# Eight output steps in every attention tile, ahead of the third transposes, and a common tile of three passes a part

**Trace summary.** The page is one execution under the profiler, slowest core; times in us unless marked ns, Lnnn a source line. Parts: engine busy times, 40 slices in busy tenths (PEclk is TensorE's granted clock), DMA queues, the critical chain, the costliest instruction groups (busy, mean ns, idle before and its releaser), DMA issues.

```text
span 1232.0 us, 20089 instructions
## 1 busy us (share of the span) xinstructions
PE 1222.2 (99%) x7649; PEld 1127.6 (92%) x7649; DVE 810.5 (66%) x1722; ACT 589.2 (48%) x1228; POOL 663.3 (54%) x547
## 2 busy tenths in 40 slices
PE   8999999999999999999999999999999999999999
PEld 7999999999999899999989989999998998998998
DVE  7999999986877236776476375375375376476444
ACT  7999999844444244444353243243243243243221
POOL 6688888728976485554254254264264254254220
DMA  6777777401111421222221221221221221222112
GB/s 169 114 122 120 128 121 121 96 18 35 53 52 52 137 87 35 85 69 68 57 83 52 68 86 52 69 86 52 69 86 52 69 79 59 69 69 69 52 35 94
DMA packets 98832, 95.26 MB, mean 77 GB/s; under 512 B 14512, under 2 KB 73200, under 8 KB 98736
## 3 DMA queue, kind: packets, MB, share of 16 engines
q1 hardware_dynamic: 98416, 93.63, 30.8%
q10 hardware_dynamic: 320, 0.34, 0.1%
HBM read 88.47 MB, written 2.40 MB: 74 GB/s over the span
## 4 chain that ended last, share of the span: by engine, by line
PE 93%; ACT 5%; issue 1%; DVE 0%; DMA 0%; ACTq 0%
PE bank L1330 15%; PE bank L1332 14%; PE bank L1331 14%; PE bank L1572 11%; PE bank L1573 11%; PE bank L1574 11%; PE bank L1210 5%; PE bank L1183 4%; PE bank L1223 3%; PE bank L1224 3%; ACT probs L1686 2%; ACT pT_hi L1600 2%; PE bank L1296 1%; PE bank L1298 1%; PE bank L1297 1%; ACT k_st L1625 1%
## 5 line engine op out<-in xcount | busy, mean ns | idle before, releaser
L2275 DVE TENSOR_TENSOR c<-bank,c 128x256 f32<-128x256 f32 (+1 forms) x448 | 197.3, 456 | 281.8 <-PE bank L1332 275.3
L1114 POOL TENSOR_TENSOR w_lo<-w_raw,w_hi 128x512 fp32r<-128x512 f32 x128 | 163.7, 1300 | 287.9 <-ACT w_hi L1600 287.9
L1573 PE MATMUL bank<-w_lo,h_hi 128*128 128x512 f32 x578 | 225.2, 390 | 0.0
L1572 PE MATMUL bank<-w_hi,h_hi 128*128 128x512 f32 x578 | 225.1, 390 | 0.0
L1574 PE MATMUL bank<-w_hi,h_lo 128*128 128x512 f32 x578 | 224.4, 388 | 0.0
L1885 ACT ACTIVATE h_hi<-c 128x256 fp32r<-128x256 f32 (+1 forms) x256 | 112.5, 445 | 160.4 <-DVE c L2275 160.1
L1574 PEld LDWEIGHTS bank<-w_hi,h_lo 128*128 128x128 f32 x578 | 108.5, 188 | 22.9
L1600 ACT ACTIVATE c<-bank 128x256 f32<-128x256 f32 (+1 forms) x64 | 26.3, 410 | 214.9 <-PE bank L1332 214.9
L1572 PEld LDWEIGHTS bank<-w_hi,h_hi 128*128 128x128 f32 x578 | 108.6, 188 | 20.8
L1573 PEld LDWEIGHTS bank<-w_lo,h_hi 128*128 128x128 f32 x578 | 108.6, 188 | 20.0
L2038 DVE TENSOR_REDUCE part_min<-bank 128x1 f32<-128x288 f32 (+2 forms) x216 | 108.6, 552 | 21.1 <-PE bank L1224 19.5
(11 more groups left out here) (224 smaller groups left out, 3192.3 us busy)
## 6 DMA issues: line engine op xcount, KB each, us to landing
w_raw<-in_moe_w SPq DMA_DIRECT2D x64, 512.0 KB, 3.6
w_raw<-in_moe_w SPq DMA_DIRECT2D x64, 256.0 KB, 3.1
q_raw<-in_q SPq DMA_DIRECT2D x30, 288.0 KB, 4.8
k_raw<-in_k SPq DMA_DIRECT2D x30, 288.0 KB, 9.1
v_raw<-in_v SPq DMA_DIRECT2D x16, 288.0 KB
wo_raw<-in_moe_w_out SPq DMA_DIRECT2D x12, 384.0 KB, 3.4
gv_raw<-in_moe_w_gate SPq DMA_DIRECT2D x12, 256.0 KB, 3.0
gv_raw<-in_moe_w_val SPq DMA_DIRECT2D x12, 256.0 KB, 3.4
```

Of the source, the lines that this page charges most:

```text
L1114: ins = nc.gpsimd.tensor_tensor(w2_lo[:, u % 2, c], w2_raw[:, c], f32(w2_hi[:, u % 2, c]), ALU.subtract)
L1572: nc.tensor.matmul(dst, hh, wh, start=(first and c == 0), stop=False)
L1573: nc.tensor.matmul(dst, hh, wl, start=False, stop=False)
L2275: nc.vector.tensor_tensor(dst[:, 0:w], bank[:, (u + b) % 3, 0:w], other[:, 0:w], ALU.add).then_inc(done, 1)
```

**Starting point.**

| | before |
|---|---|
| median of 3 runs | 1233.84 us (1233.33 to 1233.89) |
| the profiled execution's own time | 1233.8 us |
| its span in the profile | 1232.0 us |
| granted TensorE clock | 1.00 |
| TensorE (PE) busy over the span | 1222.2 us, 99% |
| VectorE (DVE) busy | 810.5 us, 66% |
| ScalarE (ACT) busy | 589.2 us, 48% |
| GpSimd (POOL) busy | 663.3 us, 54% |
| 133 to 170 us, busy of 37.0: PE, DVE, ACT, POOL | 36.56, 34.06, 33.67, 31.22 us |

**Task.**

```python
# q, k, v: (2, 8, 1152, 64)
q_pool = q.reshape(B, H, S // 2, 2, D).mean(axis=3)          # 576 queries
scores = scale * np.matmul(q_pool, k.transpose(0, 1, 3, 2))  # 576 x 1152
scores = scores - np.max(scores, axis=-1, keepdims=True)
attn = np.exp(scores)
attn = attn / (np.sum(attn, axis=-1, keepdims=True) + 1e-09)
return np.matmul(attn, v)
```

**Change tried.** AV_STEPS becomes 8, so that each slot from the fifth tile on has eight steps. In a slot they come between the second and the third part of the transposes. The two halves of a head's output use banks 6 and 7 in turn, and the third transposes always use bank 5. The heads of a pair keep their high and low parts in opposite halves of the partitions, so that the low query parts of both heads share one tensor; a new tensor k_both holds the high key parts of both heads, copied by two DMAs a pair, and the common tile of pairs 1 to 7 takes three passes a part. In pair 0 it still takes four. GpSimd does the split of the second head's values earlier, between two key pieces. Cut to its core:

```diff
-AV_STEPS = (9, 9, 9, 9, 6, 6, 6, 9, 9)
+AV_STEPS = 8
...
             q_hi = pair("q_hi", [PARTS, QT * PARTS], F32R)
-            q_lo = pair("q_lo", [PARTS, QT * PARTS], F32R)
+            q_lo, = allocate(s, [("q_lo", [PARTS, 2 * QLEN], F32R)])
             v_st = pair("v_st", [PARTS, KCH, PARTS], F32R)
...
             o_all = allocate(s, [(f"o_all{n}", [PARTS, QLEN], F32) for n in range(ORING)])
-            o_other, r_rows, part_min, nmax, den, rcol, split_scale = allocate(s, [
+            o_other, r_rows, part_min, nmax, den, rcol, split_scale, k_both = allocate(s, [
                 ("o_other", [PARTS, QLEN], F32),
...
                 ("rcol", [PARTS, 2, QT], F32),
-                ("split_scale", [PARTS, 2], F32)])
+                ("split_scale", [PARTS, 4], F32),
+                ("k_both", [PARTS, SEQ], F32R)])
...
+        def k_scale(h):
+            return split_scale[:, 2 * (h % 2):2 * (h % 2) + 1]
+        def q_scale(h):
+            return split_scale[:, 2 * (h % 2) + 1:2 * (h % 2) + 2]
+        def q_lo_of(a, rows):
+            return q_lo[rows_of(rows), a * QLEN:(a + 1) * QLEN]
...
         def q_there(h):
-            return q_lo_done[h > 0], h if h else len(FIRST_QPIECES)
+            return q_lo_done[h > 0], h if h else len(FIRST_QPIECES) + 1
...
         def fill_bank(g, j):
-            if j < 2:
-                return 3 + j
-            return 5 + g % 2 if g < PAIR * NHEAD // 2 - 1 else 5
+            return 3 + j
...
-        def o_bank(h, u):
-            return 6 if known(h, NHEAD - 1) and u == 0 else 7
+        def o_bank(u):
+            return 6 + u
...
+            def load_both(p):
+                h = 2 * p
+                sp.wait_ge(k_hi_done, 2 * (h + 1))
+                sp.wait_ge(s_ready, 3 * (PAIR * (p - 1) + COMMON + 1))
+                for a in range(2):
+                    rows = rows_of(1 - a)
+                    sp.dma_start(f32(k_both[rows]), f32(k_st[(h + a) % KRING][rows])).then_inc(both_loaded, 16)
...
                 if h < LAST:
+                    load_both(p + 1)
                     sp.wait_ge(v_split, h + 2)
...
                 a = h % 2
-                at = (rows_of(1), q_cols(a))
+                rows = 1 - a
                 pool.wait_ge(*((q_hi_done, h + 1) if h < 2 else (q_hi_late_done, h - 1)))
-                nc.gpsimd.tensor_tensor(q_lo[a][at], q_sum[a][rows_of(1)], f32(q_hi[a][at]),
+                if h == 1:
+                    at = (rows_of(rows), slice(0, DIM))
+                    nc.gpsimd.tensor_tensor(k_both[rows_of(rows), PARTS + DIM:2 * PARTS], q_sum[a][at],
+                                            f32(q_hi[a][rows_of(rows), DIM:2 * DIM]), ALU.subtract)
+                nc.gpsimd.tensor_tensor(q_lo_of(a, rows), q_sum[a][rows_of(rows)], f32(q_hi[a][rows_of(rows), q_cols(a)]),
                                         ALU.subtract).then_inc(q_lo_done[1], 1)
...
                 if p >= 1:
+                    pool.wait_ge(*((v_split, h) if p == 1 else (x_done, p - 1)))
                     split_k(h + 1)
...
                     split_second_k(1)
+                    pool.wait_ge(*k_there(1, 2))
                 split_v(h, 0)
...
                     sum_q(h + 2)
-                    split_k(h + 2)
+                    split_k(h + 2, (0,))
+                    split_v(h + 1, 1)
+                    split_k(h + 2, (1,))
                     sum_q(h + 3)
...
                     gv_chunk0()
-                split_v(h + 1, 1)
+                    split_v(h + 1, 1)
                 if p >= 1:
...
-                    own_bank = h == NHEAD - 1 and u == 0
-                    pe.wait_ge(p_lo_done, 3 * (PAIR * (h // 2) + AV_TILES[a][u]) - (0 if own_bank else 1))
-                    if h == NHEAD - 1 and u == 1:
+                    pe.wait_ge(p_lo_done, 3 * (PAIR * (h // 2) + AV_TILES[a][u]) - 1)
+                    if h == NHEAD - 1 and u == 0:
+                        pe.wait_ge(tail_shifted, 1)
+                    elif h == NHEAD - 1:
                         pe.wait_ge(o_copied, 2 * h)
-                    elif h == LAST and u == 1:
-                        pe.wait_ge(tail_shifted, 1)
-                    elif (h >= 1 or u == 1) and h < NHEAD - 1:
-                        pe.wait_ge(o_copied, 2 * h + u)
+                    elif h >= 1:
+                        pe.wait_ge(o_copied, 2 * h + u - 1)
                 if c == KEYS[2] // PARTS and not lo:
...
                 src = (pT_lo if lo else pT_hi)
-                mm = nc.tensor.matmul(bank[:, o_bank(h, u), 0:QHALF], v_st[a][:, c], src[:, a, c, u * QHALF:(u + 1) * QHALF],
+                mm = nc.tensor.matmul(bank[:, o_bank(u), 0:QHALF], v_st[a][:, c], src[:, a, c, u * QHALF:(u + 1) * QHALF],
                                       start=(i == 0), stop=(i == 2 * KCH - 1))
...
             def score(pair, i, j):
-                heads = (0, 1) if i == COMMON else (int(i > COMMON),)
-                for a in heads:
+                keys = slice(SCORE_KEYS[j], SCORE_KEYS[j + 1])
+                low = slice(i * PARTS, (i + 1) * PARTS)
+                def high(a, start):
                     t = i - COMMON * a
-                    qs = slice(t * PARTS, (t + 1) * PARTS)
-                    ks = k_st[(2 * pair + a) % KRING][:, SCORE_KEYS[j]:SCORE_KEYS[j + 1]]
-                    nc.tensor.matmul(scores(j), q_hi[a][:, qs], ks, start=(a == heads[0]), stop=False)
-                    mm = nc.tensor.matmul(scores(j), q_lo[a][:, qs], ks, start=False, stop=(a == heads[-1]))
+                    ks = k_st[(2 * pair + a) % KRING][:, keys]
+                    nc.tensor.matmul(scores(j), q_hi[a][:, t * PARTS:(t + 1) * PARTS], ks, start=start, stop=False)
+                    return ks
+                if i != COMMON:
+                    ks = high(int(i > COMMON), True)
+                    mm = nc.tensor.matmul(scores(j), q_lo[:, low], ks, start=False, stop=True)
+                elif pair == 0:
+                    ks = high(0, True)
+                    nc.tensor.matmul(scores(j), k_both[:, 0:PARTS], ks, start=False, stop=False)
+                    ks = high(1, False)
+                    mm = nc.tensor.matmul(scores(j), k_both[:, PARTS:2 * PARTS], ks, start=False, stop=True)
+                else:
+                    for a in range(2):
+                        high(a, a == 0)
+                    mm = nc.tensor.matmul(scores(j), q_lo[:, low], k_both[:, keys], start=False, stop=True)
                 mm.then_inc(s_ready, 1)
...
                         pe.wait_ge(*k_there(h, 1))
+                if i == COMMON and pair >= 1:
+                    pe.wait_ge(both_loaded, 32 * pair)
                 if g == 1:
...
                 score(pair, i, 2)
-                if g >= 1:
-                    for j in range(NKB):
-                        if g >= 2 and j < 2:
-                            pe.wait_ge(p_lo_done, 3 * (g - 2) + j + 1)
+                for j in range(NKB):
+                    if j == NKB - 1:
+                        if g < COMMON:
+                            warm(7, WARM_TILE)
+                        else:
+                            av_of_slot(*divmod(g - COMMON, PAIR))
+                    if g >= 2:
+                        pe.wait_ge(p_lo_done, 3 * (g - 2) + j + 1)
+                    if g >= 1:
                         fill_p(g - 1, j)
-                if i < COMMON and pair >= 1:
-                    for n in range(sum(AV_STEPS[:i]), sum(AV_STEPS[:i + 1])):
-                        av(2 * pair - 1, n)
-                if i < COMMON and pair == 0:
-                    warm(7, WARM_TILE)
-                if i >= COMMON:
-                    for n in range(sum(AV_STEPS[COMMON:i]), sum(AV_STEPS[COMMON:i + 1])):
-                        av(2 * pair, n)
+            def av_of_slot(pair, slot):
+                for n in range(AV_STEPS * slot, AV_STEPS * (slot + 1)):
+                    a, step = divmod(n, 4 * KCH)
+                    if 2 * pair + a < NHEAD - 1:
+                        av(2 * pair + a, step)
...
                     dve.wait_ge(q_hi_done, 1)
-                lo_part(q_lo[0][at], q_sum[0][at], q_hi[0][at], q_lo_done[0])
+                lo_part(q_lo[at], q_sum[0][at], q_hi[0][at], q_lo_done[0])
+            def first_common_lo():
+                dve.wait_ge(const_done, 7)
+                dve.wait_ge(q_hi_done, 1)
+                at = (rows_of(1), slice(COMMON * PARTS, QLEN))
+                lo_part(k_both[rows_of(1), 0:DIM], q_sum[0][at], q_hi[0][at], q_lo_done[0])
...
                     p_lo(g - 2, 2)
+                if g == 1:
+                    first_common_lo()
                 if g < 2:
```

More of the change, by code:

```diff
@@ L305, in build @@
         const_done = sem("const_done")
-        eps_set = sem("eps_set")
+        both_loaded = sem("both_loaded")
         scale_set = sem("scale_set")
@@ L544, in pT_and_bank @@
             return (dst[:, int(a), c0:c1, q0:q0 + PARTS], src.rearrange("p (c n) -> p c n", c=c1 - c0))
-        def known(h, value):
```

(32 more changed lines are left out.)

**Effect.** New time over old: 1.0124, so slower.

The changed kernel takes 1248.86 us (median of 6, 1244.81 to 1252.69) beside 1233.78 us of the kernel before (median of 6): 1.0124 times as long, 95% interval 1.011 to 1.0139. It is slower by 15 us, where I had forecast 3.6 us faster and a range that ended at 1234.5.

A forecast was written before the change was run, and what follows sets the result against it. In the attention tiles TensorE, the scores-to-exp chain, VectorE and ScalarE were taken as nearly equally binding. Savings of 3.5 + 0.7 us, less a few tenths, made about 3.7 us: 1230.2 us, range 1227.0 to 1234.5.

The forecast's parts named there:

- the load of the shared keys has most of a pair's 30 us and stays off the path: DMA copy into k_both: claimed to have most of a pair's 30 us to land, so it adds no time.
- The common tile: Tile of 4.23 us beside a 3.23 us neighbour: three matmuls fewer in seven pairs save 0.50 us each, 3.5 us in all.
- The regular tile: Eight-step attention tiles: held by the exp chain near 3.22 to 3.25 us, taken as 3.25 against 3.26; 0.1 us a pair.
- the way to end slower: Third transposes wait for VectorE's read of their single bank: 3.33 us a tile, 64 tiles lose 5 us, 1235.5 us.
- My sum: TensorE's own work in an eight-step tile: 3.28 us, 0.13 less for a step, about 0.09 more, claimed as about 3.21.
- the second change: Steps ahead of the third transposes: an added switch from transposes to products, first step about 0.09 us longer than usual.
- the two tiles with six steps: Attention tiles of six output steps: 3.23 us with about 0.4 us less TensorE work, so claimed to end on the exp.

**Why the prediction was wrong.**

I predicted 1230.2 us from 1233.84; the changed kernel took 1248.86, 1.24% more. Point by point:

**The step that failed: "the load of the shared keys has most of a pair's 30 us and stays off the path".** I looked only at when the copied keys are needed. The main cause of the measured outcome is what that copy and GpSimd's new order do to other loads. The copy waits in an in-order queue for the last high keys of the pair that it copies, and all later loads stand behind it: at the first stall the value and key loads were issued 6.3 and 7.4 us later than before. GpSimd's new order, which the prediction put at nothing without a reason, makes it wait for the second head's values (11.34 us on the way in one pair) ahead of the next head's keys and queries. In the profiled execution five stalls of TensorE cost 12.6 us, and two of them were followed by tiles at half the clock, 4.8 us more. With the copy moved to the start of its own pair and the value split put back last, 1248 us became 1232.7 to 1233.6, no more than before the change. One of these edits alone left it at about 1247: with the copy moved the waits for low queries grew from 6.0 to 10.0 us, with the value split put back those for late keys from 5.4 to 9.1. That fits two loads that are both late, of which only the later one shows.

**The copy's own traffic, which I hadn't priced at all.** GpSimd's new order and the two waits in the DMA queue, put into the kernel before without any copy, cost 0.30%. The changed kernel with the copies cut to 32 of 1152 keys took 1239.5 us beside 1248.2 for the whole. So of some 14 us the bytes of the copies make 8.7. They cost that only in these placements: with both edits the same bytes are copied and the loss is gone, so what they hurt are loads that have no slack left. That the lowered clock multiplies it fits the traces (in the profiled executions a mean of 0.996 with the whole copies and 1.00 with the short ones, of which two others had 0.997 and 0.998), but no run separates its share. The Trainium skill, "DMA: Bandwidth & Descriptors", "Issuing engines are not separate DMA queues", says that DMAs of all issuing engines run on the same 16 engines and interleave; by that another queue would cure the order but not the traffic. No run here tried it.

**The common tile: right.** For three matmuls less I took 0.50 us in each of seven tiles. Measured 3.70 to 3.76 us against 4.23, so 0.5. With three passes alone and the copy placed at or near the start of its pair, the kernel took 0.14 to 0.19% less than before, 2 us of the 3.5; the rest went into waits of about 1 us for the copy or for late keys.

**The regular tile: mis-sized.** For a tile with eight steps I took 3.25 us against 3.26 before, and so a gain of 0.7 us; it is 3.29 in every undisturbed tile. With eight steps a tile, ahead of the third transposes, one bank for these and two for the outputs, and nothing else of the change, the kernel took 1235.93 us beside 1234.12 of before, 0.17% more. By the traces the mechanism is the one that I had named as the way to end slower, one bank for the third transposes: they wait 0.20 us in each tile for VectorE's read. I had put that loop at 3.33 us. My sum was off besides: 3.28 us less 0.13 for a step plus 0.09 for the second change is 3.24 us of TensorE's work and not 3.21. And of the two tiles with six steps behind the common one I had read only the first, 3.23 us; the second lasts 3.29. The change of place itself is free: nine or six steps ahead of the third transposes, with two banks for these, measured 0.9999 of before. In that run the 0.09 us that I charged for a second change from transposes to products can be seen in the rows, but didn't lengthen the kernel.

**The range.** The only slower way that I had priced was that loop, with 1235.5 us. The diff put a new instruction into one in-order stream (a DMA queue) and moved one in another (GpSimd's), and I had followed neither to what stands behind it. The trace of before could have warned me: between 133 and 170 us GpSimd was busy for 31.2 of 37 us and the DMA engines for 0.80 of their time.

**What stays open:** why the keys still come up to 0.8 us late at the fourth tile of pairs 1, 3 and 6 with the copy issued first in its pair, why a key load stalled TensorE for 2.33 us in one execution without any copy, and how much of the loss is clock rather than wait in executions other than the profiled one.

**What to carry to other kernels.**

A new wait in an in-order queue is paid by everything that stands behind it, so ask of each moved or added instruction who waits for the ones behind it in its stream, and not only whether its own result is in time. Two starving paths hide each other: mending one gained 1 to 2 us, mending both 15, so a single repair that brings nothing is no proof that the cause is another. Before a buffer is halved (two third banks to one), add up the loop that its single copy closes, in this kernel minimum, low part, transposes, scores.

**What the runs showed of the hardware.**

- An idle time of TensorE of 2.95 us took the clock to 0.50, where it stayed until about 110 us, some 5.8 us after work had resumed, and made a 3.29 us tile 5.76. Idle times of 2.13 and 2.49 us left the clock at 1.00, yet in another execution of the same kernel 1.77 us took it to 0.50, once work had resumed. In one execution of the kernel before with GpSimd's order and the queue's waits, 2.48 us left the tile behind at 4.23 us and 2.46 us made it 5.82. So a stall of this size may or may not cost another 1.3 to 2.5 us.
- Fourteen copies of 288 KB within the core cost 8.7 us in some 240 where the loads beside them had no slack, though one took only 3.9 us to land in the median, and nothing measurable where the loads had slack.
- The key load that stalled TensorE most was 12.34 us on its way with the copies, and such loads that stalled it took 12.65 and 13.89 us in kernels without any copy; so a landing as long as this doesn't need the copies.
- The first transpose behind a 288-column product costs nothing extra (0.13 us), while the first product behind transposes takes 0.22 us to the next instead of 0.13.
